# Last stage of a three-part kernel: one 512-column matmul for high and low weights, sums moved to GpSimd

## What was changed

High weights and low weights of a product go into one matmul of 512 columns with the high tokens, whose two halves of a bank are two columns of results; the low tokens by the high weights are added to the first half. So every product now has a bank of its own, and all tiles use the same seven banks. ScalarE copies each product's bank (512 columns) to SBUF, and GpSimd adds the two halves and forms the output tile, 14 sums of 256 columns per tile. In the last tile only the first four products are wide, and VectorE does the sums. The low parts of the summed weights (`sum_w_lo`) move from VectorE to GpSimd, ScalarE's `sum_w_hi(3)` stands after the copies of the first two tiles, and the stores of a tile are issued one and two quarters later.

```diff
@@ -63,6 +63,9 @@
 NQ, NQP = len(QUARTERS), NPLAIN * NGRP
 
 ORDER = (0, 3, 5, 1, 4, 2, 6)
+
+NWIDE_LAST = 4
+OUT_SUMS = 14
 
 S_ORDER = (S1, S3, S2, S4)
 LOW = {B11: 0, T1: 3, B22: 2, T3: 5, B21: 4, T4: 6, T2: 7}
@@ -210,7 +213,11 @@
         bl = [place(f"bl{i}", [2, 8, P], bq_at[i] + 7168, F32R) for i in range(4)]
         bt = [place(f"bt{i}", [2, 8, P], bq_at[i] + 7168) for i in range(4)]
         oo = [place(f"oo{i}", [2, DM], z_w + 4 * 4096 + i * 4096) for i in range(2)]
-        c1, u2, u3, uw = (place(n, [WIDE], z_raw + i * 1024) for i, n in enumerate(("c1", "u2", "u3", "uw")))
+
+
+        ev_at = [z_cl + i * 2048 for i in range(5)] + [z_w + 6 * 4096 + 15360 + i * 2048 for i in range(2)]
+        assert ev_at[4] + 2048 <= z_tab and ev_at[6] + 2048 <= z_xc2
+        ev = [place(f"ev{i}", [2, WIDE], ev_at[i]) for i in range(7)]
 
         rmsg_s = place("rmsg_s", [KB], z_tab)
         eps_s = place("eps_s", [1], z_tab + 32)
@@ -412,10 +419,12 @@
             first, step = (x, apart[r]) if kk == 0 else (4 * A12 + x, 4 * (A22 - A12))
             return wq[r][:, first:first + step + 1:step, :]
 
-        def out_bank(T, i):
-
-            n = ORDER.index(i)
-            return bank[((0, 1, 6, 7), (4, 5, 2, 3))[T % 2][n // 2]][:, n % 2 * WIDE:(n % 2 + 1) * WIDE]
+        def out_bank(n):
+
+            return bank[(0, 1, 6, 7, 4, 5, 2)[n]][:, :]
+
+        def two_columns(T, n):
+            return T < NTO - 1 or n < NWIDE_LAST
 
         def plain_bank(T, th):
             return bank[(4, 2)[T] + th][:, :]
@@ -645,7 +654,8 @@
 
             def store_out(T, th):
                 if T >= NPLAIN:
-                    sp.wait_ge(s_od, 7 * (T - NPLAIN) + (7, 5)[th])
+                    done = (11, 9) if T == NTO - 1 else (OUT_SUMS, 10)
+                    sp.wait_ge(s_od, OUT_SUMS * (T - NPLAIN) + done[th])
                 elif th:
                     sp.wait_ge(s_qd, T + 1)
                 else:
@@ -664,9 +674,10 @@
                     sp.wait_ge(s_o, 7 * (k - NQP + 1))
                     load_b(k + 4)
                 T, r = QUARTERS[k]
-                if r == NGRP - 1:
-                    store_out(T, 1)
-                    store_out(T, 0)
+                if T > NPLAIN and r < 2:
+                    store_out(T - 1, 1 - r)
+            for th in (1, 0):
+                store_out(NTO - 1, th)
             for i in range(2):
                 sp.wait_ge(d_out[i], 32 * len(range(i, NTO, 2)))
 
@@ -981,24 +992,32 @@
                     if T == NPLAIN and i in S_ORDER:
                         pe.wait_ge(s_wSh, 4 * r + S_ORDER.index(i) + 1)
                         pe.wait_ge(s_wSl, 4 * r + S_ORDER.index(i) + 1)
-                    if r == 0 and n % 2 == 0:
-
-                        if T == 2:
-
-                            pe.wait_ge(s_c if n < 4 else s_d, 4 * GALL)
-                        elif T == 3:
-
-                            pe.wait_ge(s_qd if n % 4 else s_qe, n // 4 + 1)
-                        else:
-                            pe.wait_ge(s_od, 7 * (T - 2 - NPLAIN) + (1, 4, 6, 7)[n // 2])
-                    o = out_bank(T, i)
+                    if r == 0:
+
+                        if T > NPLAIN:
+                            pe.wait_ge(s_oe, 7 * (T - 1 - NPLAIN) + n + 1)
+                        elif n == 0:
+                            pe.wait_ge(s_c, 4 * GALL)
+                        elif n == 2:
+                            pe.wait_ge(s_d, 4 * GALL)
+                        elif n == 4:
+                            pe.wait_ge(s_qe, 1)
+                        elif n == 5:
+                            pe.wait_ge(s_qd, 1)
+                        elif n == 6:
+                            pe.wait_ge(s_qe, 2)
+                    o = out_bank(n)
                     for c in range(2):
                         xh, xl = bh[b][:, HIGH[i], c, :], bl[b][:, c, LOW[i], :]
                         first, last = r == 0 and c == 0, r == NGRP - 1 and c == 1
                         wh, wl = w[:, 4 * i + c, :], w[:, 4 * i + 2 + c, :]
-                        pe.matmul(o, xh, wh, start=first and n % 2 == 0, stop=False, skip_group_check=True)
-                        pe.matmul(o, xh, wl, start=False, stop=False, skip_group_check=True)
-                        mm = pe.matmul(o, xl, wh, start=False, stop=last, skip_group_check=True)
+                        if two_columns(T, n):
+                            pe.matmul(o, xh, w[:, 4 * i + c:4 * i + c + 3:2, :], start=first, stop=False,
+                                      skip_group_check=True)
+                        else:
+                            pe.matmul(o[:, 0:WIDE], xh, wh, start=first, stop=False, skip_group_check=True)
+                            pe.matmul(o[:, 0:WIDE], xh, wl, start=False, stop=False, skip_group_check=True)
+                        mm = pe.matmul(o[:, 0:WIDE], xl, wh, start=False, stop=last, skip_group_check=True)
                     mm.then_inc(s_o, 1)
 
             for k in range(NQP):
@@ -1401,12 +1420,16 @@
                 act.wait_ge(s_q, 2 * last_quarter(T) + 1)
                 act.activation(oo[T][:, 0, :], plain_bank(T, 0), ACT.Copy).then_inc(s_qe, 1)
 
-            def first_product(T):
-                n = T - NPLAIN
-                act.wait_ge(s_o, 7 * (last_quarter(T) - NQP) + 2)
-                if n:
-                    act.wait_ge(s_od, 7 * (n - 1) + 6)
-                act.activation(c1[:, :], out_bank(T, 0), ACT.Copy).then_inc(s_oe, 1)
+            def product_out(T, n):
+                act.wait_ge(s_o, 7 * (last_quarter(T) - NQP) + n + 1)
+                if T > NPLAIN:
+                    act.wait_ge(s_od, OUT_SUMS * (T - NPLAIN))
+                act.activation(ev[n][:, :, :].rearrange("p two w -> p (two w)"), out_bank(n), ACT.Copy).then_inc(s_oe, 1)
+
+            def products_out(T):
+                for n in range(7):
+                    if two_columns(T, n):
+                        product_out(T, n)
 
             plain_b_hi(1)
             parabola(GALL - 1, 0)
@@ -1426,16 +1449,16 @@
             sum_w_hi(2)
             b_hi(8)
             b_hi(9)
-            sum_w_hi(3)
             plain_out(0)
             plain_out(1)
+            sum_w_hi(3)
             T = NPLAIN
             for k in range(10, NQ):
                 if k == last_quarter(T) + 3:
-                    first_product(T)
+                    products_out(T)
                     T += 1
                 b_hi(k)
-            first_product(T)
+            products_out(T)
 
 
         @block.vector
@@ -1656,12 +1679,6 @@
                     raw, hi, lo = w_plain(r, n)
                     dve.wait_ge(s_wAh, 4 * r + n + 1)
                     dve.tensor_tensor(lo, raw, hi.bitcast(F32), ALU.subtract).then_inc(s_wAd, 1)
-
-            def sum_w_lo(r):
-                for n, i in enumerate(S_ORDER):
-                    dve.wait_ge(s_wSh, 4 * r + n + 1)
-                    dve.tensor_tensor(wq[r][:, 4 * i + 2:4 * i + 4, :], w_last(r, i),
-                                      wq[r][:, 4 * i:4 * i + 2, :].bitcast(F32), ALU.subtract).then_inc(s_wSl, 1)
 
             def plain_b_lo(k):
                 i = k % 3
@@ -2005,51 +2022,54 @@
             plain_w_lo(2)
             joined(GALL - 1, 3)
             plain_b_lo(3)
-            sum_w_lo(0)
             plain_b_lo(4)
-            sum_w_lo(1)
             plain_b_lo(5)
             wq_sums(3)
             plain_w_lo(3)
             plain_b_lo(6)
             plain_b_lo(7)
-            sum_w_lo(2)
 
             def plain_out(T):
                 dve.wait_ge(s_q, 2 * last_quarter(T) + 2)
                 dve.tensor_copy(oo[T][:, 1, :], plain_bank(T, 1)).then_inc(s_qd, 1)
 
-            def gather(T):
-
-                o, n, k = oo[T % 2], 7 * (T - NPLAIN), 7 * (last_quarter(T) - NQP)
-                dve.wait_ge(s_oe, T - NPLAIN + 1)
-                dve.tensor_tensor(u2[:, :], out_bank(T, 3), c1[:, :], ALU.add).then_inc(s_od, 1)
-                dve.wait_ge(s_od, n + 1)
-                dve.wait_ge(s_o, k + 4)
-                dve.tensor_tensor(u3[:, :], out_bank(T, 5), u2[:, :], ALU.add).then_inc(s_od, 1)
+            def last_gather():
+
+                T = NTO - 1
+                o, n, k, e = oo[T % 2], OUT_SUMS * (T - NPLAIN), 7 * (last_quarter(T) - NQP), 7 * (T - NPLAIN)
+                dve.wait_ge(s_od, n)
+                dve.wait_ge(s_oe, e + 1)
+                dve.tensor_tensor(ev[0][:, 0, :], ev[0][:, 0, :], ev[0][:, 1, :], ALU.add).then_inc(s_od, 1)
...
                 dve.wait_ge(d_out[T % 2], 32 * (T // 2))
-                dve.tensor_tensor(o[:, 1, WIDE:DM], out_bank(T, 1), u3[:, :], ALU.add).then_inc(s_od, 1)
-                dve.tensor_tensor(uw[:, :], out_bank(T, 1), u2[:, :], ALU.add).then_inc(s_od, 1)
-                dve.wait_ge(s_od, n + 4)
+                dve.tensor_tensor(o[:, 1, WIDE:DM], ev[3][:, 0, :], ev[2][:, 1, :], ALU.add).then_inc(s_od, 1)
+                dve.wait_ge(s_od, n + 7)
+                dve.wait_ge(s_o, k + 5)
```

(84 more changed lines are left out.)

## The computation

```python
def _moe2_ref(x, w_in, w_out):
    h = x @ w_in                      # 2304x512 @ 512x2048
    g = np.where(h >= 1, h, np.where(h <= -1, 0.0, (h + 1) ** 2 / 4.0))
    return (g @ w_out).astype(np.float32)   # 2304x2048 @ 2048x512
```

## Baseline

| | |
|---|---|
| time, median of 3 runs | 864.13 us (861.08 to 864.45) |
| the profiled execution | 862.5 us, its span 860.7 us |
| busy share of the span | PE 99%, DVE 77%, ACT 57%, POOL 19% |
| granted TensorE clock | 0.998 |
| chain that ended last | PE 94%, DVE 2% |

### One profiled run, no edit

The page is one execution under the profiler, slowest core; times in us unless marked ns, Lnnn a source line. Parts: engine busy times, 40 slices in busy tenths (PEclk is TensorE's granted clock), DMA queues, the critical chain, the costliest instruction groups (busy, mean ns, idle before and its releaser), DMA issues.

```text
span 860.7 us, 17850 instructions
## 1 busy us (share of the span) xinstructions
PE 850.8 (99%) x7332; PEld 829.3 (96%) x7332; DVE 659.1 (77%) x883; ACT 490.2 (57%) x736; POOL 162.5 (19%) x107
## 2 busy tenths in 40 slices
PE   8999999999999999999999999999999999999998
PEld 5889999999999999999999999999999889999998
DVE  4689966477965776988767999766667988888884
ACT  3657644455654566545334579887778945333331
POOL 0326263444863565000000000000000000000000
PEclk9999999999999999999999999999999999999999
DMA  9893232333335433553251004342446564444441
GB/s 255 252 261 100 78 102 80 104 105 105 105 104 160 137 127 126 187 166 95 71 165 31 21 28 133 139 159 98 145 159 232 185 195 147 125 140 129 124 127 70
DMA packets 109008, 113.46 MB, mean 132 GB/s; under 512 B 6784, under 2 KB 85696, under 8 KB 108928
## 3 DMA queue, kind: packets, MB, share of 16 engines
q1 hardware_dynamic: 108928, 112.33, 41.5%
HBM read 74.55 MB, written 37.75 MB: 130 GB/s over the span
## 4 chain that ended last, share of the span: by engine, by line
PE 94%; DVE 2%; issue 1%; SPq 1%; ACT 1%; DMA 1%; DVEq 0%; ACTq 0%
PE pair L805 17%; PE pair L807 17%; PE pair L806 17%; PE pair L999 5%; PE pair L1001 5%; PE pair L1000 5%; PE pair L895 5%; PE pair L897 5%; PE pair L896 5%; PE pair L738 2%; PE pair L686 2%; PE pair L750 2%; PE pair L970 2%; PE pair L969 2%; PE pair L971 2%; PE pair L712 1%
## 5 line engine op out<-in xcount | busy, mean ns | idle before, releaser
L805 PE MATMUL pair<-xc,wc 128*128 128x288 f32 x672 | 199.6, 297 | 1.0 <-ACT cp L1141 0.8
L806 PE MATMUL pair<-xc,wc 128*128 128x288 f32 x672 | 198.2, 295 | 0.0
L807 PE MATMUL pair<-xc,wc 128*128 128x288 f32 x672 | 197.6, 294 | 0.0
L1141 ACT ACTIVATE cp<-pair 128x576 f32<-128x576 f32 x160 | 103.6, 647 | 153.5 <-PE pair L807 148.2
L2076 POOL TENSOR_TENSOR wc<-wt,wc 128x512 fp32r<-128x512 f32 x78 | 123.2, 1603 | 117.0 <-ACT wc L1068 103.2
L805 PE MATMUL pair<-xc,wr 128*128 128x288 f32 x448 | 132.8, 297 | 0.5 <-ACT cp L1141 0.4
L806 PE MATMUL pair<-xc,wr 128*128 128x288 f32 x448 | 132.2, 295 | 0.0
L807 PE MATMUL pair<-xc,wr 128*128 128x288 f32 x448 | 131.7, 294 | 0.0
L805 PEld LDWEIGHTS pair<-xc,wc 128*128 128x128 f32 x672 | 125.9, 187 | 2.2 <-issue 1.9
L807 PEld LDWEIGHTS pair<-xc,wc 128*128 128x128 f32 x672 | 126.5, 188 | 0.0
L806 PEld LDWEIGHTS pair<-xc,wc 128*128 128x128 f32 x672 | 126.1, 188 | 0.0
(11 more groups left out here) (154 smaller groups left out, 1690.4 us busy)
## 6 DMA issues: line engine op xcount, KB each, us to landing
b_scratch<-cb SPq DMA_DIRECT2D x32, 576.0 KB, 2.9
a_scratch<-cb SPq DMA_DIRECT2D x24, 576.0 KB, 2.9
y<-a_scratch SPq DMA_DIRECT2D x16, 864.0 KB, 6.1
wt<-wB SPq DMA_DIRECT2D x72, 128.0 KB, 2.8
bt<-b_scratch SPq DMA_DIRECT2D x28, 256.0 KB, 2.7
bt<-b_scratch SPq DMA_DIRECT2D x56, 128.0 KB, 2.9
a_k<-kT SPq DMA_DIRECT2D x16, 288.0 KB, 5.4
a_q<-qT SPq DMA_DIRECT2D x16, 288.0 KB, 4.7
```

Source lines behind the costliest of these rows:

```text
L805: pe.matmul(o, wh, xh, start=FIRST[i] and j == 0, stop=False, skip_group_check=True)
L806: pe.matmul(o, wh, xl, start=False, stop=False, skip_group_check=True)
L807: mm = pe.matmul(o, wl, xh, start=False, stop=j == 1, skip_group_check=True)
L1141: act.activation(copied(g, n)[:, :, :], pair[(X, Q, X, X)[n]][:, :, 0:HALF], ACT.Copy).then_inc(s_c, 1)
```

## Timing with the edit

The kernel now needs 1.4% more time.

The changed kernel takes 876.01 us (median of 4 runs, 874.75 to 877.8) against 864.29 us for the kernel before on the same chip (861.08 to 865.87): a ratio of 1.0145, 95% interval 1.0115 to 1.0175. It is slower by 1.5%. The forecast was 859.3 us, so it missed the range and the direction.

What follows compares the result with a forecast made beforehand. The prediction took TensorE's gapless matmuls to bound the last stage; 368 pairs saving 0.013 us each gave 4.9 us as the whole gain, so 859.3 us against 864.13, range 856.0 to 863.5.

Steps and rivals of the forecast that it cites:

- VectorE would only shed work: Last stage: VectorE only loses work through the change and should stay off the critical path; no size was given.
- TensorE bounds the last stage without gaps: Last stage: 1176 matmuls of 256 columns follow each other without a gap, 0.120 us each.
- A wide and a narrow matmul in place of three narrow ones save 0.013 us, 4.9 us in all: Last stage: two narrow matmuls cost 0.240 us, a wide one 0.227; 368 pairs save 4.9 us, all on the critical path.
- GpSimd and ScalarE stay off the path: Last stage: ScalarE evicts in 582 ns, under 0.69 us per product; GpSimd's 14 sums take 12 to 13 of a tile's 19 us.
- The tail stays: After the last matmul: one addition of 0.41 us and the store still follow, so the end is unchanged.
- The way to a slower kernel: Last stage: GpSimd sums of 1.6 us hold back evictions and banks, some 3 us per tile, ending near 872 us; slower had 0.11.

## Looking back

### Why the prediction was wrong

The main cause of the measured 1.5% is that GpSimd's reads of SBUF hold up VectorE, whose results TensorE needs. The forecast said that VectorE would only shed work, and that is the step that failed: in the changed kernel VectorE's subtractions of 1024 columns took 1546 ns in place of 1219. With the weight subtractions back on VectorE and GpSimd only filling the buffers of its sums with zeros, which reads nothing, they took 1218 ns, and the kernel 858.8 us against 861.7 for the kernel before beside it. With the weight subtractions back and GpSimd's sums left at work the kernel took 865.9 us against 861.9, and its last stage 144.5 us in place of 137.6.

- **TensorE bounds the last stage without gaps, so its pace sets the time.** Right for the kernel before. After the change VectorE became the limit: its subtraction of 1024 columns went from 1219 to 1546 ns and its sums of 256 columns from 425 to 750 ns, it was busy 106 of 110 us against 90, and TensorE's matmuls waited for it ten times in the last stage, 5.4 us in all. With GpSimd's sums cut from 256 to 8 columns and the weight subtractions back on VectorE, the same wide matmuls took 859.1 us, 0.27% under the kernel before, in place of 1.5% over it.
- **A wide and a narrow matmul in place of three narrow ones save 0.013 us, 4.9 us in all.** The direction was right, the size half to three quarters. With the weight subtractions on VectorE and GpSimd's sums cut to 8 columns, the last stage took 138.8 us against 141.2, so 2.4 us, 0.0065 us for each of 368 pairs: wide and narrow matmuls alternate at 0.354 us for the two, against 0.360 for three narrow ones. Where GpSimd only filled buffers in place of the sums, the stage took 137.6 us, 3.6 us less than before, and most of its pairs took 0.347 us, which is the forecast saving of 0.013. Why the same two matmuls run at one pace or the other is open. The price had come from a run of wide matmuls only: 189 steps in 42.9 us (673.2 to 716.1), 0.227 us each. The prediction writes 142.9 us there; its 0.227 belongs to 42.9.
- **GpSimd and ScalarE stay off the path.** ScalarE's evictions did: they took 607 ns each, TensorE never waited for a bank, and they were all in place in the 859.1 us run. TensorE's weight loads did wait for ScalarE's high parts of the tokens, eight times, 6.8 us in all, which was not forecast; with GpSimd's sums cut to 8 columns, and every eviction still there, these waits were gone. GpSimd's 14 sums took 0.88 to 1.45 us each, 15.9 us of a tile in place of the estimated 12 to 13, still inside the tile (the shortest sum took 0.73 us, under the 0.8 to 0.9 of the estimate). But off the path is not out of the way: they stretched VectorE's instructions. Cutting the sums alone took the last stage from 146.4 to 139.8 us.
- **The weight subtractions were only counted as relief for VectorE.** They were the larger half. On GpSimd they ran beside VectorE in the stage of the first two tiles, where VectorE has the tokens' low parts to deliver; one delivery came late, TensorE stood for 4.9 us, and then worked at 0.43 us a matmul in place of 0.23 for eight matmuls at a granted clock of 0.53, near the level of 1.2 GHz. That stage grew from 43.6 to 50.3 us. Put back on VectorE, it took 43.6 us again; with them on GpSimd in the kernel before, and nothing else changed, it took 50.4 us and the kernel 0.75% more.
- **The tail stays.** Nearly: the last addition began 0.76 us after the start of the last matmul in place of 0.33, behind the other sums of the last tile, which now wait for ScalarE's copies. It costs 0.5 us.
- **The way to a slower kernel.** GpSimd was named, contention with VectorE too, and 872 us was the price. The chain was another: not slow sums that hold back evictions and banks, but slow VectorE instructions that hold back tokens, and it acted in an earlier stage too.

The rows for the right answer stood in the profile of the kernel before. There, between 97 and 350 us, GpSimd was busy 133 of 253 us beside VectorE. VectorE's combinations of 576 columns with one operand in PSUM took 755 ns each, and the one with both operands in SBUF 918 ns (count, busy us, mean ns, idle time before):

```profile
L1729 DVE TENSOR_TENSOR cb<-cp,cp 128x576 f32<-128x576 f32 x23 | 21.1, 918 | 9.8 <-ACT cp L1141 9.8
...
L1718 DVE TENSOR_TENSOR cb<-pair,cp 128x576 f32<-128x576 f32 x22 | 16.6, 756 | 46.4 <-PE pair L807 40.1 <-DMA a_scratch<-cb 6.1
```

A minimum, median and maximum of 745/753/1839 ns for the first of these lines over the whole kernel, against 745/759/760 for the second, says the same: their medians agree, and only the first is ever stretched. In the last stages all of VectorE's work on tokens and weights has both operands in SBUF, and the sums that left it had one in PSUM. So the change took from VectorE 42 sums of some 0.42 us that GpSimd could not disturb and 16 subtractions of 0.68 us that it could, and left it all the work on tokens, which it can.

The Trainium skill states the rule: in "SBUF — State Buffer", section "Who interferes with whom", an instruction of VectorE with two SBUF inputs contends with a GpSimd instruction that reads SBUF, and not with one that only writes it; with at most one SBUF input it does not contend (outside certain faster modes). This case agrees on all three: 425 ns became 750 beside sums, stayed 425 beside fills, and 755 ns with an operand in PSUM stayed 755. Of VectorE's two-port modes the same section says that whichever instruction is issued first holds the shared ports to its end while the other blocks. The records here fit a wait of that kind, though no run tests it: the median subtraction of 1024 columns lost 0.54 us and the median sum of 256 columns 0.42 us, under the 0.73 us of one undisturbed GpSimd sum.

### What to carry to other kernels

Before work goes to an idle GpSimd, list what VectorE does in that stretch with both operands in SBUF: each such instruction may take longer, here 0.23 to 0.33 us on average. Set the sum of that (here 43 us over the 28 quarters of the last stage) against the work that leaves VectorE (42 sums, about 18 us) and VectorE's slack, if VectorE feeds the limiting engine. Nor is the work free elsewhere: with the 14 sums per tile on VectorE too, whose instructions were then undisturbed, the last stage took 148.9 us against 144.5 with them on GpSimd, and the kernel 1.1% more than the kernel before. No kernel here that has the wide matmuls and computes the whole output beat the kernel before. Price a matmul of another width in the order in which it will run, not from a stage of one width. An idle gap of the limiting engine can cost more than itself when its clock falls.

### What the runs showed of the hardware that was not expected

- The disturbance goes both ways, and it shows in the durations, not as a wait: GpSimd's sum of 8 columns took 0.20 us in some places of the tile and 0.88 us on average in another, where VectorE's long subtractions run:

```profile
L2167 POOL TENSOR_TENSOR oo<-ev,ev 128x8 f32<-128x8 f32 x6 | 5.3, 882 | 0.5
...
L2171 POOL TENSOR_TENSOR oo<-ev,ev 128x8 f32<-128x8 f32 x6 | 1.2, 200 | 0.5
```

- VectorE looked busier without doing more: its busy time in 740 to 850 us rose from 90.1 to 106.1 us, although it had seven sums per tile fewer. Here a busy share that rose while the count of instructions fell (144 to 107) was held-up time.
- 4.9 us of idle time were enough for TensorE's granted clock to fall to the lower level; the gaps of up to 0.8 us in the last stage of the changed kernel were not (1.00 there). With the 14 sums on VectorE, a wait of 1.82 us was followed by a granted clock of 0.50 from 749 to 752 us, and four later waits of 0.97 to 1.67 us by none.
- The same alternation of wide and narrow matmuls ran at 0.353 us a pair with GpSimd's sums cut to 8 columns and, after one wait, at 0.347 with fills in their place. No run shows why.
